# A layer of gated products in two halves, and four moves in the order of the work around it

## The diff under test

In `make_out` TensorE waits at the start of each block product only for the high part of h, does high by high and low by high for both column halves s, then waits for the low part and does high by low for both. In the phases of the later thirds VectorE takes out P1 + P2 (`c11`) before P6 (`u`); `make_h` waits for `c11` before its first block product and for `u` before its second one. P4 (`a4`) is taken out before the low part of S3 is made, but for the last phase. In the first stage ScalarE's copy `round_wo(3)` comes after the copy of `a_sb`.

```diff
-EVAC = ("a4", "a5", "a7", "u", "c11", "a53")
+EVAC = ("a4", "a5", "a7", "c11", "u", "a53")
+EVAC_FINAL = ("a4", "a5", "a7", "u", "c11", "a53")
...
-            order = EVAC_LATE if T < NTH - 1 and w == PH - 1 else EVAC
+            order = EVAC if w < PH - 1 else EVAC_LATE if T < NTH - 1 else EVAC_FINAL
... make_h
                     block(0, A11, B11, s, BA[s], True)
+                if w:
+                    pe.wait_ge(evac, evac_no(T, w - 1, "u"))
                 for s in range(2):
                     block(1, S3, T3, s, BE[s], True)
... make_out
                 def block(n, first_bank, first):
+
+                    def term(s, kt, w_part, h_part, begins=False, ends=False):
+                        at = kt * 256 + s * P
+                        return pe.matmul(ps[:, first_bank + s, 0:N], w2s[:, n, w_part, at:at + P],
+                                         hw[:, H_PLACE[n], h_part, kt, :], start=begins, stop=ends, skip_group_check=True)
+
+                    pe.wait_ge(hw_hi, max(hw_count(T, w, a) for a in H_ORDER[:n + 1]))
+                    for s in range(2):
+                        for kt in range(2):
+                            term(s, kt, HI, HI, first and kt == 0)
+                            term(s, kt, LO, HI)
                     pe.wait_ge(hw_lo, max(hw_count(T, w, a) for a in H_ORDER[:n + 1]))
                     for s in range(2):
                         for kt in range(2):
-                            at = kt * 256 + s * P
-                            last = product(ps[:, first_bank + s, 0:N], lambda part: w2s[:, n, part, at:at + P],
-                                           lambda part: hw[:, H_PLACE[n], part, kt, :], first and kt == 0, kt == 1)
+                            last = term(s, kt, HI, LO, False, kt == 1)
                         last.then_inc(O_MADE[n], 1)
... ScalarE, run_pair
-                    round_wo(3)
                 next_ab(4)
...
                 copy(a_sb[:, 0, :], ps[:, BA[0], 0:N]).then_inc(ab_a, 1)
+                if T == 0 and j == NPAIR - 1:
+                    round_wo(3)
... VectorE, later_phase
                 gate(H12, block_of(BB[0]), 0)
-                low(S3, H21)
+                if final:
+                    low(S3, H21)
...
                     add_to(acc_t[:, G4], 2, "a4").then_inc(evac, 1)
+                    low(S3, H21)
...
+                dve.wait_ge(o2_made, 2 * V + 2)
+                add_to(acc_t[:, G11], 0, "c11").then_inc(evac, 1)
                 dve.wait_ge(o6_made, 2 * V + 2)
                 add_to(c2[:, GU], 2, "u").then_inc(evac, 1)
-                dve.wait_ge(o2_made, 2 * V + 2)
-                add_to(acc_t[:, G11], 0, "c11").then_inc(evac, 1)
```

## What the kernel has to compute

```python
# attention: q, k, v are (4, 8, 576, 64); scores, softmax and output within each chunk of 64
x = attn_out                                   # (2304, 512)
x = ((x @ w_a) * (x @ w_b)) @ w_out            # (2304,512) @ (512,1536) twice, then (1536,512)
p = domain_probs / (domain_probs.sum(-1, keepdims=True) + 1e-09)
for e in range(4):
    h = np.maximum(x @ w1[e], 0.0)             # (2304,512) @ (512,1024)
    out += p[:, e:e + 1] * (h @ w2[e])         # (2304,1024) @ (1024,512)
```

## Where the time went without the edit

| what | value |
| --- | --- |
| median of three runs | 1173.84 us |
| the profiled execution's own time | 1173.81 us |
| its span in the trace | 1172.0 us |
| PE (TensorE matmul) busy | 1165.0 us, 99% |
| PEld (weight load) busy | 1127.5 us, 96% |
| DVE (VectorE) busy | 860.1 us, 73% |
| ACT (ScalarE) busy | 502.9 us, 43% |
| chain that ended last, share on PE | 91% |
| granted TensorE clock | 0.9 or more of full speed in all 40 slices |
| idle of PEld before the loads of L695 for `w2s` | 3.4 us in all |
| idle of PEld before the loads of L695 for `w1s` | 2.3 us in all |
| idle of PEld before the loads of L695 for `wab` | 0.8 us in all |

### Profiler output for the unedited kernel

How to read it: one execution, slowest core, us unless ns; L and a number is a source line. 1 busy time by engine, 2 the same in 40 slices (tenths; PEclk the granted TensorE clock), 3 DMA queues, 4 the chain that set the end, 5 groups by cost and what they waited for, 6 DMA issues and landing times.

```text
span 1172.0 us, 18777 instructions
## 1 busy us (share of the span) xinstructions
PE 1165.0 (99%) x7604; PEld 1127.5 (96%) x7604; DVE 860.1 (73%) x1148; ACT 502.9 (43%) x868; POOL 0.7 (0%) x6
## 2 busy tenths in 40 slices
PE   9999999999999999999999999999999999999998
PEld 8999998889999899999999999999999999999998
DVE  6786889888878893367877777797346687777788
ACT  6555464444534542244444333344233533333334
POOL 0000000000000000000000000000000000000000
PEclk9999999999999999999999999999999999999999
DMA  7396885979888699938776876747794877676761
GB/s 272 131 347 238 301 319 204 353 277 363 324 308 308 257 413 355 328 137 342 297 266 253 277 281 259 259 162 279 254 355 180 331 262 265 249 265 250 263 251 72
DMA packets 73162, 319.54 MB, mean 273 GB/s; under 512 B 7340, under 2 KB 13812, under 8 KB 56692
## 3 DMA queue, kind: packets, MB, share of 16 engines
q1 hardware_dynamic: 72644, 317.56, 72.9%
q10 hardware_dynamic: 432, 0.79, 0.2%
HBM read 221.81 MB, written 96.51 MB: 272 GB/s over the span
## 4 chain that ended last, share of the span: by engine, by line
PE 91%; DVE 4%; DMA 2%; ACT 1%; issue 1%; SPq 0%; DVEq 0%; ACTq 0%
PE ps L695 30%; PE ps L697 29%; PE ps L696 29%; DMA kept_w<-w 1%; PE ps L704 1%; PE ps L723 1%; DMA kept_w<-lone 1%; PE ps L712 1%; PE ps L731 0%; PE ps L767 0%; DVE acc L2076 0%; DVE hw L1711 0%; DVE w L1711 0%; DVE three L1711 0%; ACT three L1134 0%
## 5 line engine op out<-in xcount | busy, mean ns | idle before, releaser
L1134 ACT ACTIVATE ps<-ps 128x384 f32<-128x384 f32 (+1 forms) x184 | 91.3, 502 | 191.0 <-PE ps L697 188.7
L695 PE MATMUL ps<-x,wab 128*128 128x384 f32 x504 | 169.2, 336 | 0.1
L697 PE MATMUL ps<-x,wab 128*128 128x384 f32 x504 | 168.4, 334 | 0.0
L696 PE MATMUL ps<-x,wab 128*128 128x384 f32 x504 | 168.4, 334 | 0.0
L1134 ACT ACTIVATE hw<-xraw 128x768 fp32r<-128x768 f32 x112 | 95.0, 848 | 139.5 <-DVE xraw L2203 58.5
L695 PE MATMUL ps<-x,w1s 128*128 128x384 f32 x448 | 152.0, 339 | 0.0
L695 PE MATMUL ps<-hw,w2s 128*128 128x384 f32 x448 | 150.9, 337 | 0.0
L697 PE MATMUL ps<-x,w1s 128*128 128x384 f32 x448 | 149.8, 334 | 0.0
L697 PE MATMUL ps<-hw,w2s 128*128 128x384 f32 x448 | 149.8, 334 | 0.0
L696 PE MATMUL ps<-hw,w2s 128*128 128x384 f32 x448 | 149.8, 334 | 0.0
L696 PE MATMUL ps<-x,w1s 128*128 128x384 f32 x448 | 149.7, 334 | 0.0
(11 more groups left out here) (205 smaller groups left out, 2312.0 us busy)
## 6 DMA issues: line engine op xcount, KB each, us to landing
wab<-kept_ab SPq DMA_DIRECT2D x70, 512.0 KB, 5.7
w1s<-kept_w SPq DMA_DIRECT2D x32, 1024.0 KB, 6.4
w2s<-kept_w SPq DMA_DIRECT2D x16, 2048.0 KB, 7.5
w1s<-kept_w SPq DMA_DIRECT2D x16, 1536.0 KB, 6.2
w2s<-kept_w SPq DMA_DIRECT2D x16, 1536.0 KB, 6.2
kept_ab<-wab SPq DMA_DIRECT2D x42, 512.0 KB, 6.2
raw<-in_w SPq DMA_DIRECT2D x16, 1024.0 KB, 10.1
kept_w<-w SPq DMA_DIRECT2D x16, 1024.0 KB, 12.6
```

What stands on the lines that cost most here:

```text
L695: pe.matmul(dst, stat(HI), mov(HI), start=first, stop=False, skip_group_check=True)
L696: pe.matmul(dst, stat(HI), mov(LO), start=False, stop=False, skip_group_check=True)
L697: return pe.matmul(dst, stat(LO), mov(HI), start=False, stop=last, skip_group_check=True)
L1134: return act.activation(dst, src, ACT.Copy)
```

## Forecast, written ahead of the run

TensorE was taken to bound the later thirds, so only breaks in its matmul rhythm could be won: 2.6 + 1.3 = 3.9 us, or 1169.9 us, shaded to 1170.1 us, with a range of 1169.0 to 1172.4.

## On the chip

New time over old: 0.9969, so close to no change.

| what | before | after |
| --- | --- | --- |
| median time | 1173.37 us (7 runs) | 1169.36 us (7 runs) |
| ratio after / before | | 0.9969, 95% interval 0.9958 to 0.9981 |
| the profiled execution's own time | 1173.81 us | 1172.66 us |
| its span | 1172.0 us | 1170.9 us |
| PE busy, PEld busy | 1165.0, 1127.5 us | 1161.0, 1128.9 us |

The kernel is 4.0 us faster by the medians, 3.6 us by the ratio (0.31% of 1173). Both traces hold 18777 instructions, 7604 matmuls among them; what went is time between matmuls.

A forecast was written before the change was run, and what follows sets the result against it.

The forecast's parts named there:

- The sum: Later thirds: 2.6 + 1.3 = 3.9 us won, or 1169.9 us, shaded to 1170.1 us.
- the split in halves: Starts of second layers, later thirds: TensorE's wait for the first low part goes; 16 x 0.16 = 2.6 us won.
- the swap: Starts of next phases, later thirds: P1 + P2 ready some 0.9 us sooner; 0.09 us at each of 14, 1.3 us.
- P4 ahead of S3's low part: Later thirds' phases: brings forward the copy that seeds P6, but no break stood there; counted 0.
- The danger that it did name: Second layers: 112 added waits at 0.05 us each would add 5.6 us, giving 1175.5 us; given little, slower 0.05.
- The copy in the first stage: First stage, ScalarE's copy moved: may be worth up to a few tenths of a us; counted 0.
- The last phase: End of the last phase: hangs on VectorE's chain and gains nothing of its own.

## Looking back

### Why the prediction was right, and where it was right by luck

**The main cause.** The change is 4.0 us faster (1169.36 against 1173.37 us, ratio 0.9969, interval 0.9958 to 0.9981), because TensorE no longer stops at two places in the phases of the later thirds: 0.16 us at each of the 16 starts of a second layer, where it waited for the first low part of h, and 0.06 to 0.10 us at each of the 14 starts of a first layer that follows another phase, where it waited for P1 + P2 to be taken out. By the traces the phases of the second third took 2.06 us less and those of the last third 1.93 us less, until its last second layer. That last stretch is now 218.40 us, exactly 1260 matmuls at 0.1733 us.

**The sum.** The prediction took 16 x 0.16 = 2.6 us for the split in halves and 14 x 0.09 = 1.3 us for the swap, 3.9 us together, and shaded the time of 1169.9 us that this gives to 1170.1 us. The total was right: the stretches of the later thirds give 3.99 us. The 16 starts gave 2.6 us as priced, the 14 starts 1.2 us, since five of them had lost only 0.06 or 0.07 us, and small late steps that the sum did not have gave the last 0.2.

**Where it was luck.** The prediction priced the two parts one by one, as if each gain stood alone, and it does not. With the split alone the kernel took 1173.30 us (ratio 0.9997): nothing. With the swap alone it took 1172.37 us, about 1.4 us less. With both it took 1170.03 us. VectorE is the reason. In a phase of the last third it works from the first gated block to P1 + P2 without a wait (the longest gap between two of its instructions is 0.13 us, before and with the split alone), and it starts on P1 + P2 28.20 us after the phase begins, whether TensorE entered the second layer early (28.20 us with the split alone) or late (28.21 us before); in the six phases after it, it is 28.3 us in both. So the 0.16 us won at one start was waited out at the next, where the step grew from 0.19 to 0.35 us. Only when P1 + P2 comes sooner in VectorE's order can TensorE keep it: in the changed kernel VectorE starts on it 27.24 us after the phase begins. The prediction saw both breaks and had P1 + P2 some 0.9 us sooner, but it used that for the 0.09 us break alone and did not ask whether the first 0.16 us hung on it too. The sum held because the swap was in the change and gives more room than both breaks need.

**The mechanism of the split.** It is the place of the wait, not the order of the matmuls: with the swap, the new order and the wait on the low part still ahead of the block, the kernel took 1172.21 us, beside 1172.37 for the swap alone. The first block carries more than half of it, 0.80 of 1.36 us in the last third's stretch (219.76 us with the swap alone). With the split in that block alone, and the swap, the stretch took 218.96 us, and 218.40 with all seven split; the 0.56 us are a late start at the fifth block, whose low part is only just ready when TensorE comes sooner.

**P4 ahead of S3's low part.** The prediction counted 0, as no break stood there. In the whole change that holds: without this move the kernel took 1169.17 us. But that 0 was luck as well. The move delays the low part of S3 by one VectorE instruction of 0.95 us, and without the split in halves that makes the kernel 13 us slower (1186.84 us with the move alone, 1186.31 us for the whole change without the split). With the split the low part is in time by some 0.45 us. The prediction looked for a gain from the move and never priced the delay, which was a larger loss than the one that it named.

**The danger that it did name.** As the strongest way to a slower time it named 0.05 us for each of 112 added waits, 5.6 us, and gave it little. The whole change with yet 112 more waits took 1169.03 us, no more than without (1169.36 us): a wait that is already met costs nothing here that can be measured.

**The copy in the first stage.** Counted as 0, allowed up to a few tenths: the traces give 0.38 us (97.90 to 97.52 us). With this copy alone moved the kernel took 1173.40 us, ratio 0.9997, which the timing can't tell from nothing.

**The last phase.** It was said to gain nothing of its own, and from the start of the last second layer to the end it took 18.66 us before and 18.72 after: the late steps at its start went, and the end still hangs on VectorE, whose five last sums end the chain that ended last in both traces.

### What to carry to other kernels

- When one engine is 99% busy, list its breaks and ask of each what sets the time at which it ends. If a second engine works through without a pause between two breaks, a gain at the first is lost at the second; find the order in the second engine that frees sooner what is waited for, and make both changes together.
- Where an operand comes in two parts from two engines, do the work that needs the early part first and wait for the late one as late as possible. That slack is also what makes other moves harmless; without it one such move cost 13 us here.
- Price a reordering from both sides: what comes sooner, and what comes later by as much.

### What the runs showed of the hardware that was not expected

- A matmul of 384 columns in this format, with a weight load for each, starts every 0.1733 us, and one of 512 columns every 0.227 us (by the distance of starts, at a granted clock of 1.00). At 2.4 GHz that is about 416 and 545 cycles, in both cases the columns and some 32 more. A stretch of 1260 such matmuls kept this to 0.01 us.
- A wait that lasts only a little costs in two places: the matmul starts late (0.087 us at a second layer) and the next one follows late too (0.25 us instead of 0.17). The listed idle time of PE shows none of it; the distance of starts does, and in part the idle time of PEld. Where TensorE waited for VectorE it started 0.14 us behind the end of VectorE's instruction (962.19 to 962.33).
- The load of K for one attention block kept TensorE idle for 2.25 us in one trace, for 0.32 and 0.12 us in two others, and not at all in the ten others that are compared here, all of nearly the same program. The Trainium skill's page DMA: Bandwidth & Descriptors, Rules for kernel authors, advises to issue a DMA early and to wait on its semaphore late. Here K was issued at 169.3 us and wanted at about 180, and in this trace that was not early enough; no run tried an earlier issue.
- Two traces can differ where nothing was changed: the step near 408 us, where TensorE waits for a low part of h at the end of the first third, was 0.43 to 1.24 us with the same code there. A single trace is not enough to credit an edit with less than that.
